# Sparse attention, routed experts and a channel MLP: value products ahead of transpositions in each attention step, and changed stage boundaries

### What is the reference?

```
# attention: q, k, v are (4, 8, 576, 64)
scores = q @ k.T / 8
scores = where(scores >= max(scores) - tau, scores, -1e9)
attn = exp(scores - max); attn /= sum(attn) + 1e-9
x = attn @ v, heads joined: (4, 576, 512)
# routed experts: E = 8, F = 1024
logits = x @ w_gate
fresh = argmax(logits); local = sigmoid(x @ w_local)
e[s] = fresh[s] if s == 0 or local[s] < 0.5 else e[s - 1]
x = softmax(logits)[e] * (relu(x @ w1[e]) @ w2[e])
# channel MLP
xn = (x - mean) / sqrt(var + 1e-6) * g_ln
out = x + relu(xn @ w_ch1) @ w_ch2
```

### What was edited?

In each attention step TensorE issues the value products of tile i-2 before the transpositions of tile i-1; no other engine's order within these steps changes. After the last pair, columns and logits are taken in three groups on the score banks. The high part of weight set 1 moves from GpSimd to ScalarE, and the subtraction of its low part to after the first gathers. In the routing, the subtraction for the softmax moves behind the code, and 20 lane comparisons become four broadcast ones. The gain is multiplied into `w_ch1` during the expert stage instead of into the normalised rows.

```diff
@@ TensorE
+            def last_columns(group):
+                par = (HP - 1) % 2
+                pe.wait_ge(s_norm, (HP - 1) * NT + MIX + 2 + LAST[group][-1])
+                for at, j in enumerate(LAST[group]):
+                    mm = pe.transpose(last_bank[group][:, at * P:(at + 1) * P], x_pair[:, par, j, :], ident[:, :])
...
+            def last_step(hp, par):
+                transpose_tile(*back(hp, 0, par, 1))
+                pv_tile(*back(hp, 0, par, 2))
+                last_columns(0)
+                pv_tile(*back(hp, 1, par, 2))
+                last_logits(0)
+                last_columns(1)
+                last_logits(1)
+                last_columns(2)
+                last_logits(2)
+
             def step(hp, par, has_tiles, has_prev, has_prep):
+                if not has_tiles:
+                    return last_step(hp, par)
                 for i in range(NT):
                     if has_tiles and i < NT - 1:
                         score_tile(hp, i + 1, par)
                     elif has_prep and i == NT - 1:
                         score_tile(hp + 1, 0, 1 - par)
+                    if has_prev if i < 2 else has_tiles:
+                        pv_tile(*back(hp, i, par, 2))
                     if has_prev if i < 1 else has_tiles:
                         transpose_tile(*back(hp, i, par, 1))
-                    if has_prev if i < 2 else has_tiles:
-                        pv_tile(*back(hp, i, par, 2))
...
@@ GpSimd
-            pool.wait_ge(s_norm, HP * NT)
-            split_half(1, 1, 0)
             pool.wait_ge(s_xst[0], 16 * HP)
             pool.wait_ge(s_xst[1], 16 * HP)
             pool.wait_ge(s_from, 1)
             for t in range(2 + RING):
                 gather_rows(t)
-            split_half(1, 1, 1)
+            for half in range(2):
+                c = slice(half * HS, (half + 1) * HS)
+                pool.wait_ge(w_hi1, half + 1)
+                pool.tensor_tensor(w_hl[:, 1, 1, c], w_raw[:, c], w_hl[:, 1, 0, c].bitcast(F32),
+                                   ALU.subtract).then_inc(w_sp[half], 1)
...
+            for half in range(2):
+                pool.wait_ge(w_in[half], E * 16 + 16)
+                for c in range(KC // 2):
+                    rows = slice(half * HS + c * FC, half * HS + (c + 1) * FC)
+                    pool.tensor_tensor(w_raw[:, rows], w_raw[:, rows],
+                                       g_col[:, half * 2 + c:half * 2 + c + 1].broadcast_to([P, FC]), ALU.mult
+                                       ).then_inc(w_gain, 1)
+            pool.wait_ge(w_gain, KC)
             split_later(E, 0)
...
-                for j in range(TB):
-                    t = b * TB + j
-                    pool.wait_ge(c_xn, t + 1)
-                    pool.tensor_tensor(xn[:, t % 2, :], xn[:, t % 2, :], g_row[:, :], ALU.mult).then_inc(c_xg, 1)
@@ ScalarE, after the attention steps
-            act.wait_ge(s_ex0, 1)
-            act.activation(ex[:, :, :], ex[:, :, :], ACT.Exp).then_inc(s_ex, 1)
+            act.wait_ge(s_norm, HP * NT)
+            for half in range(2):
+                c = slice(half * HS, (half + 1) * HS)
+                act.wait_ge(w_in[half], 32)
+                act.copy(w_hl[:, 1, 0, c], w_raw[:, c]).then_inc(w_hi1, 1)
+                if half == 0:
+                    act.wait_ge(s_ex0, 1)
+                    act.activation(ex[:, :, :], ex[:, :, :], ACT.Exp).then_inc(s_ex, 1)
@@ VectorE, routing
             link(dve.tensor_reduce(mx[:, :], lg[:, :, 0:E], AX.X, ALU.max))
-            dve.tensor_tensor(ex[:, :, :], lg[:, :, 0:E], wide(mx[:, :]), ALU.subtract).then_inc(s_ex0, 1)
...
             dve.tensor_tensor(code[:, :], code[:, :], fresh[:, :], ALU.mult).then_inc(s_code, 1)
+            dve.tensor_tensor(ex[:, :, :], lg[:, :, 0:E], wide(mx[:, :]), ALU.subtract).then_inc(s_ex0, 1)
...
-            for t in range(TT):
-                dve.tensor_scalar(in_lane[:, t, :], lane[:, :], to_lane[:, t:t + 1], row_id[:, t:t + 1],
-                                  ALU.is_equal, ALU.mult).then_inc(s_where, 1)
+            for b in range(B):
+                ts = slice(b * NJ, (b + 1) * NJ)
+                dve.tensor_tensor(in_lane[:, ts, :], lane[:, :].unsqueeze(1).broadcast_to([P, NJ, P]),
+                                  to_lane[:, ts].unsqueeze(2).broadcast_to([P, NJ, P]), ALU.is_equal).then_inc(s_where, 1)
```

More of the change, by code:

```diff
@@ L88, in build @@
         neg_tau = sb(keep, "neg_tau", [P, 1])
-        g_row = sb(keep, "g_row", [P, D])
+        g_col = sb(keep, "g_col", [P, KC])
         eps_var = sb(keep, "eps_var", [P, 1])
@@ L227, in build @@
         s_gl = sem("s_gl")
+        s_lastx = sem("s_lastx")
+        s_lastt = sem("s_lastt")
         s_lg = sem("s_lg")
@@ L249, in build @@
         w_step = sem("w_step")
+        w_gain = sem("w_gain")
+        w_hi1 = sem("w_hi1")
         w_sp = [sem("w_sp0"), sem("w_sp1")]
@@ L271, in build @@
         c_xn = sem("c_xn")
-        c_xg = sem("c_xg")
         c_tp = sem("c_tp")
@@ L333, in blocks @@
             body(NB - 1, (NB - 1) % 2, False)
+        LAST = [[0, 1], [2], [3]]
+        last_bank = [scores[:, 0, 0, :], scores[:, 0, 1, :], scores[:, 1, 0, :]]
         gate_part = bankx[:, 0:NJ * (E + 1)].rearrange("p (j e) -> p j e", e=E + 1)
@@ L388, in _ @@
             load_v(1, 1)
-            sp.dma_start(g_row[:, :], g_ln.unsqueeze(0).broadcast_to([P, D])).then_inc(s_small, 16)
+            sp.dma_start(g_col[:, :], g_ln.rearrange("(c p) -> p c", p=P)).then_inc(s_small, 16)
             sp.dma_start(wg[:, :, 0:E], w_gate.rearrange("(c p) e -> p c e", p=P)).then_inc(s_small, 16)
@@ L533, in split_half @@
                                    ALU.mult).then_inc(w_step, 1)
-                pool.wait_ge(w_step, FIRST_STEPS + s * 2 + half - 1)
+                pool.wait_ge(w_step, FIRST_STEPS + s * 2 + half - 3)
                 pool.tensor_tensor(w_hl[:, slot, 1, c], w_raw[:, c], w_hl[:, slot, 0, c].bitcast(F32),
@@ L571, in _ @@
                     split_later(g * 2 + slot, slot)
+            pool.wait_ge(s_small, 48)
+            for half in range(2):
[6 more added lines that the diff above has]
+            pool.wait_ge(w_gain, KC)
             split_later(E, 0)
@@ L681, in _, with last_logits @@
             pe.wait_ge(s_small, 48)
+            def last_columns(group):
[3 more added lines that the diff above has]
+                    mm = pe.transpose(last_bank[group][:, at * P:(at + 1) * P], x_pair[:, par, j, :], ident[:, :])
+                if group == 0:
+                    mm = pe.matmul(last_bank[0][:, 2 * P:2 * P + TAIL], x_pair[:, par, NJ - 1, :], ident[:, 0:TAIL],
+                                   start=True, stop=True)
+                mm.then_inc(s_lastx, 1)
+            def last_logits(group):
+                pe.wait_ge(s_lastt, group + 1)
+                if group == 0:
+                    pe.wait_ge(s_lg, HP)
+                for j in LAST[group] + ([NJ - 1] if group == 0 else []):
+                    mm = pe.matmul(gate_part[:, j, :], xTr[:, j * P:(j + 1) * P], wg[:, bass.ds((HP - 1) % PPB, 1), :],
+                                   start=True, stop=True)
+                if group == len(LAST) - 1:
+                    mm.then_inc(s_gl, 1)
+            def last_step(hp, par):
[8 more added lines that the diff above has]
+                last_logits(2)
             def step(hp, par, has_tiles, has_prev, has_prep):
+                if not has_tiles:
+                    return last_step(hp, par)
                 for i in range(NT):
@@ L730, in _ @@
             for t in range(TT):
-                pe.wait_ge(s_where, t + 2)
+                pe.wait_ge(s_where, t // NJ + 2)
                 mm = pe.matmul(pvo[:, 0:MT], in_lane[:, t, :], in_tile[:, t, :], start=(t == 0), stop=(t == TT - 1))
@@ L845, in transposed_at @@
                 t = b * TB + j
-                pe.wait_ge(c_xg, t + 1)
+                pe.wait_ge(c_xn, t + 1)
                 ge(pe, c_xth, t - 1)
@@ L944, in step @@
                             high(hp + 1, use, 1 - par, bankx, 0)
-                    if has_prev and i == SLOT["tails"]:
+                    if has_prev and has_tiles and i == SLOT["tails"]:
                         take_tail(hp - 1)
@@ L1102, in _, with last_taken @@
                 low(0, use, 0, first_bank[use])
+            def last_taken(group):
+                dve.wait_ge(s_lastx, group + 1)
+                if group == 0:
+                    dve.tensor_copy(xTr[:, BODY:BODY + TAIL], last_bank[0][:, 2 * P:2 * P + TAIL])
+                js = LAST[group]
+                dve.tensor_copy(xTr[:, js[0] * P:(js[-1] + 1) * P], last_bank[group][:, 0:len(js) * P]).then_inc(s_lastt, 1)
             def step(hp, par, has_tiles, has_prev, has_prep):
+                if not has_tiles:
+                    for group in range(len(LAST)):
+                        last_taken(group)
+                    return add_logits(hp - 1)
                 for i in range(NT):
@@ L1202, in _ @@
```

(13 more changed lines are left out.)

### What did one profiled run look like?

How to read it: one execution, slowest core, us unless ns; L and a number is a source line. 1 busy time by engine, 2 the same in 40 slices (tenths; PEclk the granted TensorE clock), 3 DMA queues, 4 the chain that set the end, 5 groups by cost and what they waited for, 6 DMA issues and landing times.

```text
span 1210.5 us, 20538 instructions
## 1 busy us (share of the span) xinstructions
PE 1124.7 (93%) x6836; PEld 1011.3 (84%) x6837; DVE 531.3 (44%) x1163; ACT 409.5 (34%) x820; POOL 392.3 (32%) x329
## 2 busy tenths in 40 slices
PE   4999999999999728999999899679999999999998
PEld 3999999999999717888888788479898989899897
DVE  5777777777777562222222222272130313222120
ACT  3777777677777401111111111231020201111010
POOL 1222222200000338299999994111010101001000
PEclk9999999999999858999999999879999999999999
DMA  8222222223224017955554544100100001010000
GB/s 233 53 60 49 68 69 59 49 57 78 60 49 167 22 16 207 339 180 178 183 171 156 170 153 164 62 18 9 44 1 26 27 18 35 9 43 7 19 1 26
DMA packets 109761, 100.92 MB, mean 83 GB/s; under 512 B 69344, under 2 KB 78560, under 8 KB 109216
## 3 DMA queue, kind: packets, MB, share of 16 engines
q1 hardware_dynamic: 98176, 76.32, 20.9%
q0 software_dynamic: 3440, 11.27, 3.3%
q10 hardware_dynamic: 8112, 12.88, 3.1%
HBM read 73.70 MB, written 22.04 MB: 79 GB/s over the span
## 4 chain that ended last, share of the span: by engine, by line
PE 81%; issue 5%; POOL 4%; DVE 3%; ACT 3%; DMA 1%; POOLq 0%; DVEq 0%
PE pvo L636 12%; PE scores L818 6%; PE scores L820 6%; PE scores L819 6%; PE ptr L623 5%; PE scores L613 3%; PE scores L748 3%; PE scores L750 3%; PE scores L749 3%; PE scores L614 3%; POOL w_hl L532 3%; PE pvo L748 3%; PE bankx L750 3%; PE bankx L748 3%; PE pvo L750 3%
## 5 line engine op out<-in xcount | busy, mean ns | idle before, releaser
L636 PE MATMUL pvo<-v_raw,pT 128*128 128x64 f32 (+1 forms) x1440 | 183.6, 275 | 8.8 <-ACT x_pair L894 8.1
L636 PEld LDWEIGHTS pvo<-v_raw,pT 128*128 128x128 f32 x1440 | 171.8, 192 | 22.0 <-issue 19.4
L1061 DVE SCALAR_TENSOR_TENSOR p_sb<-scores,thr,e_sb 128x576 f32<-128x576 f32 x144 | 117.7, 818 | 74.9 <-ACT e_sb L869 72.6
L535 POOL TENSOR_TENSOR w_hl<-w_raw,w_hl 128x4096 fp32r<-128x4096 f32 x16 | 144.1, 9003 | 1.3
L1020 ACT ACTIVATE hTc<-scores 128x384 fp32r<-128x384 f32 x96 | 47.2, 492 | 263.1 <-PE scores L820 263.1
L472 POOL TENSOR_TENSOR thr<-neg_tau,negm 128x1 f32<-128x1 f32 x144 | 27.3, 190 | 333.6 <-DVE negm L1052 333.6
L818 PE MATMUL scores<-xnT,w_hl 128*128 128x384 f32 x384 | 129.3, 337 | 1.5 <-DVE xnT L1291 1.5
L819 PE MATMUL scores<-xnT,w_hl 128*128 128x384 f32 x384 | 129.1, 336 | 0.0
L820 PE MATMUL scores<-xnT,w_hl 128*128 128x384 f32 x384 | 129.1, 336 | 0.0
L869 ACT ACTIVATE e_sb<-scores,negm 128x576 f32<-128x576 f32 x144 | 106.8, 742 | 57.6 <-DVE negm L1052 55.0
L532 POOL TENSOR_TENSOR w_hl<-w_raw,one 128x4096 fp32r<-128x4096 f32 x16 | 112.3, 7022 | 25.2 <-DMA w_raw<-in_moe_w 18.7
(11 more groups left out here) (191 smaller groups left out, 2043.0 us busy)
## 6 DMA issues: line engine op xcount, KB each, us to landing
w_raw<-in_moe_w SPq DMA_DIRECT2D x16, 2048.0 KB, 8.6
w_raw<-in_moe_w_ch SPq DMA_DIRECT2D x4, 2048.0 KB, 8.4
y_sorted<-y_sb ACTq DMA_DIRECT2D x25, 256.0 KB, 2.1
x_sorted<-ring SPq DMA_DIRECT2D x23, 256.0 KB, 4.5
xg<-x_sorted ACTq DMA_DIRECT2D x23, 256.0 KB, 2.9
q1T<-q1T SPq DMA_DIRECT2D x32, 144.0 KB, 2.4
out<-xm SPq DMA_DIRECT2D x18, 256.0 KB, 2.0
q_raw<-in_q SPq DMA_DIRECT2D x32, 128.0 KB, 2.4
```

The costliest lines, as they stand in the source:

```text
L535: pool.tensor_tensor(w_hl[:, slot, 1, c], w_raw[:, c], w_hl[:, slot, 0, c].bitcast(F32), ALU.subtract).then_inc(w_sp[half], 1)
L636: mm = pe.matmul(pvo[:, 0:width], pT[:, (par + i) % 2, c, :], v_raw[:, par, c, heads, :].rearrange("p h d -> p (h d)"), start=(c == 0), st ...
L1061: dve.scalar_tensor_tensor(p_sb[:, i % 3, 0:S].rearrange("p (a c) -> p a c", **two), scores[:, (par + i) % 2, :, 0:HALF], thr[:, m:m + 1], ...
```

### What were the times without the change?

| what | us |
|---|---|
| median of three runs (1210.48 to 1211.3) | 1211.18 |
| profiled execution, its own time / its span | 1212.28 / 1210.5 |
| TensorE / VectorE / ScalarE / GpSimd busy in the span | 1124.7 / 531.3 / 409.5 / 392.3 |
| mean granted TensorE clock of the span | 0.969 |
| one attention pair, 105.30 to 129.85 | 24.55 |
| in it TensorE / VectorE / ScalarE busy, granted clock | 24.07 / 19.11 / 17.70, 1.00 |
| 411 to 457 (routing): TensorE / VectorE / GpSimd busy, clock | 12.78 / 26.96 / 23.70, 0.55 |
| 777 to 800 (into the channel MLP): TensorE busy, clock | 6.24, 0.58 |
| value products waiting for `x_pair`, whole span | 8.1 (30 waits) |
| transposition of `xn` waiting for GpSimd's `xn`, whole span | 15.5 (3 waits) |

### What did the forecast say?

TensorE was taken to bound attention, busy 24.07 of 24.55 us a pair, until the reorder puts it in series with ScalarE. Sum: 1211 + 163 (series) - 16 (boundaries) = 1358 us, range 1322 to 1400; slower 0.96.

### Faster or slower?

The edit cost 17.8% of the run time.

The changed kernel took 1427.95 us (median of four, 1417.18 to 1432.66), 1.178 times the kernel before (95% interval 1.171 to 1.185). The profiled execution took 1432.66 us, its span is 1430.9 us.

The account below looks back on a forecast made before the run.

Parts of the forecast that it names:

- The series: Attention steps: value product, transposition, copy, exponential and normalisation run in series, 34.8 us a pair, 10.2 more; +163 us over 16 pairs.
- The clock: TensorE in attention: a fall of the granted clock in the new gaps would end beyond the range; not in the sum.
- The boundaries: Outside the attention steps: routing -10 us, last logits and lane compares 3 us, gain 3 us; -16 us in the sum.
- The 8.89 us comparison: Routing: with GpSimd idle after attention it falls to 0.3 us; with the 1.85 us subtraction off the path, -10 us.
- The overlapped last logits and the broadcast lane comparisons: After attention and in the routing: overlapping the logits and broadcasting the lane compares should give 3 us.
- The gain multiplications: 16 us of work that fits GpSimd's idle time; taking the gain out of the channel stage's start gives 3 us.
- The strongest way to the other side: Attention: normalisation comes early enough, as in the kernel before; only boundary gains remain, about 1196 us; faster given 0.03.

### Why the forecast had the direction and the mechanism, and too small a size

The main cause of the slowdown is the new order on TensorE in the attention steps, and nothing else in the change: with the old order put back alone the kernel took 1195.0 us against 1428.0 us, so the order costs 233 us and the boundary changes save 16 to 18 us.

**The series (forecast +163 us; right in kind).** The forecast said that in each tile TensorE's value products and transpositions and ScalarE's copy, exponential and normalisation would follow one another, because the value products need their one output bank normalised, and ScalarE normalises only after the newest copy and the next exponential. The trace shows that relay, and TensorE's wait before value products for normalised rows grew from 8.1 to 131 us. Moving ScalarE's normalisation one tile earlier brought the changed kernel from 1428 to 1260 us, though the copy still stood between each transposition and the next value products; so it is the normalisation's place behind copy and exponential that makes the series long, and not the copy alone. The forecast for a pair of heads was 34.8 us: 17.1 us of TensorE and hand-overs, and 17.7 us of ScalarE. At full clock a pair took 35.95 us: ScalarE waited 18.5 us for transpositions and was busy 17.3 us. Two terms of the waiting were short: value products that start after a wait hold TensorE 1.14 us until the transpositions start, not the 1.04 us of value products without a wait in the kernel before, and the hand-over from ScalarE back to TensorE takes 0.14 us in most tiles, not 0.1. Over 16 pairs the 1.15 us make 18 us.

**The clock (forecast: none in the sum; the step that failed).** The forecast took TensorE's durations from a stretch at granted clock 1.00, saw that gaps would open, and put a fall of the clock beyond its range without pricing it. It fell: over the attention stretch of 646 us the mean granted clock is 0.85, 1.00 before the change, with 194 us at the lower of its two levels (1.2 instead of 2.4 GHz). There the value products take 2.15 us instead of 1.14 and the transpositions 1.27 instead of 0.72, both inside the series. Over these steps TensorE waited for normalised rows 111 times, up to 2.2 us each and 131 us in all, where before the change the longest such wait was 0.5 us. With extra transpositions put into those gaps the clock stayed at 1.00, a pair took 35.95 us, and the kernel fell to 1382.2 us. So at least 45.8 us of the 233 are the clock's, and at most 187 the series'. The first pair was left without extra transpositions: its clock fell to a mean of 0.87, and it took 40.83 us where it took 23.66 before the change, 17.2 more, while a filled pair took 11.4 more. The difference of about 6 us is the clock's too, if the first pair's series costs what a later one's does; 16 times 11.4 us is the 182 us then left to the series, against the 163 of the forecast. The Trainium skill, page "TensorE: Matmul & The Clock Gate", section "A second HAM failure mode: psum-queue depth-cycling", describes, in another kernel, short idle times between groups of matmuls that make the clock swing between its levels; this trace agrees, with a mean clock of 0.95 and 0.76 in neighbouring pairs.

The forecast 1358 us plus 18 us for the series' terms and 46 us for the clock is 1422 us, 6 us short of the measured time, about what the clock cost in the first pair.

**The boundaries (forecast -16 us; right in sum).** The traces show -11.1 us in the routing, -3.4 us into the channel stage and +0.8 us elsewhere, together -13.7 us; with TensorE's old order the rest of the change gives 1195.0 against 1212.7 us of the kernel before, measured beside it. The 8.89 us comparison fell to 0.34 us, and the subtraction left the path, as forecast. In the kernel before, an instruction of GpSimd ran from 420.65 to 429.45 us, over the comparison's whole time to within 0.2 us, and now GpSimd is idle there; no run kept GpSimd busy beside the new routing, so that this alone made the difference is argued. The overlapped last logits and the broadcast lane comparisons gave about 1.1 of the 3 us expected: from the last value products to the end of the logits it is 5.9 us where it was 6.3, and from the start of the lane tables to the end of their products 5.0 where it was 5.7. The gain multiplications did fit GpSimd's idle time: the expert stage kept its length (320.6 against 320.2 us).

**The strongest way to the other side** (normalisation early enough, about 1196 us) did not come about with this order on ScalarE; 1195.0 us is the time of the kernel with TensorE's old order. With the normalisation one tile earlier, TensorE's new order still took 1260 us.

### What carries over to other kernels?

When one engine's order changes in a software pipeline, follow one buffer round all engines and count how much of the slower engines' work still has work of the first engine beside it; here three steps of cover became one, and the kernel lost 233 us though every engine had about as many instructions in the attention steps as before. Look at the other engine's order with it: moving the normalisation, which frees the single bank, ahead of ScalarE's copy and exponential gave back 168 us, yet left the kernel 3.7% slower than before. Where a forecast opens gaps on TensorE, price the lower clock as a term of its own, from the profile's rows, rather than leave it to the edge of the range. The kernel before had such rows: its ten gate-logit products took 1.24 us in attention (at 114.25 us, granted clock 1.00) and 2.31 us in the routing (at 415.84 us, at the lower level).

### What did the runs show of the hardware?

- Useless work on TensorE made the kernel faster: 80 extra transpositions in each of 14 pairs, in gaps only, took 45.8 us off, and the granted clock stood at 1.00 in these pairs.
- The changed kernel's time spread by 1.1% over four runs (1417 to 1433 us), where the kernel before spread by 0.1%; the two shorter spans (1415.4 and 1422.9 us) had the higher mean granted clocks (0.923 and 0.915), the two longer ones (1429.4 and 1430.9 us) 0.909 and 0.911.
- With the normalisation moved forward, TensorE stood idle for no more than about 0.5 us at a time in the steady pairs, and the clock still fell once in each of eight later pairs (mean 0.83, 30.7 us a pair) and in two of the first (0.94, 27.5 and 27.6 us), but not in the three pairs between them, which take 26.3 to 26.5 us with the same order of TensorE instructions. Why it fell in some pairs and not in others was not tried.
